# A linear-attention and two-layer MoE kernel: fourth own terms in another bank, one spin instead of two, outer products in column tiles of 32, a cast in two halves

## What was changed

The own terms of batch 3 go to a slice of `bank[2]` behind its outer product. The turn of batch 3 waits for the own terms of batch 2 only, and one spin stands ahead of it instead of two. The outer products of step 0 are computed by column tiles of 32 (32 and 16 rows of a head's 48), as in the later steps. ScalarE casts the first half of the high part of weight piece 0 ahead of its copy of the own terms of batch 3, and the second half where the whole was cast.

```diff
--- before.py
+++ after.py
@@ -243,7 +243,7 @@
 
         run_banks = [att[0], att[1], att[0], att[2]]
         first_scores = [bank[5:7], bank[0:2]]
-        first_sums = bank[7]
+        first_sums = [bank[7][:, 0:H]] * (B - 1) + [bank[2][:, DM:DM + H]]
         u_bank = bank[7][:, Q:Q + H]
         first_outer = [bank[2], bank[2], bank[2], bank[7]]
         first_keys = [bank[3], bank[3], bank[3], bank[7]]
@@ -771,6 +771,11 @@
                         act.wait_ge(w_mixed, 2 * q + 4)
                 nc.scalar.copy(in_order(w_chunk(w_hi, i), i), by_blocks(raw_view(i), i)).then_inc(whi_done, 1)
 
+            def whi_tiles(i, first, past):
+                part = slice(first * TILE_W, past * TILE_W)
+                act.wait_ge(*raw_landed(i))
+                return nc.scalar.copy(w_chunk(w_hi, i)[:, part], raw_view(i)[:, part])
+
             def mixed_whi(i):
                 k = (i - CHUNKS) // 2
                 act.wait_ge(w_mixed, 4 * k + 4)
@@ -786,7 +791,7 @@
                 if b > 0:
                     act.wait_ge(diag_done, b)
                 nc.scalar.copy(own.rearrange("p (q i) -> p i q", q=2),
-                               first_sums[:, 0:H].rearrange("p (i q) -> p i q", q=2)).then_inc(own_done, 1)
+                               first_sums[b].rearrange("p (i q) -> p i q", q=2)).then_inc(own_done, 1)
 
             def first_diagonal(b):
                 act.wait_ge(own_done, b + 1)
@@ -897,11 +902,12 @@
             first_keys_kept(2)
             first_middle_kept(2)
             first_diagonal(2)
+            whi_tiles(0, 0, 2)
             first_own(3)
             first_middle_kept(3)
             first_state(2)
             xhi(1, 1, 0, first_x[1])
-            whi(0)
+            whi_tiles(0, 2, 4).then_inc(whi_done, 1)
             first_keys_kept(3)
             xhi(2, 2, 0, first_x[2])
             xhi(3, 3, 0, first_x[3])
@@ -1394,19 +1400,11 @@
                             if i == PAIRS - 1:
                                 last.then_inc(scores_full, 1)
 
-            def outer(a, keys, pitch, v, into):
-                for h in range(H):
-                    q, i = h % 2, h // 2
-                    last = nc.tensor.matmul(into[ODD * q:ODD * q + D, i * D:(i + 1) * D],
-                                            keys[:, i * pitch + ODD * q:i * pitch + ODD * q + D],
-                                            v[:, h * D:(h + 1) * D], start=True, stop=True)
-                last.then_inc(outer_full, 1)
-
-            def outer_by_quarters(keys, v, into):
+            def outer_by_quarters(keys, pitch, v, into):
                 for h in range(H):
                     q, i = h % 2, h // 2
                     for rows in (slice(ODD * q, ODD * q + Q), slice(ODD * q + Q, ODD * q + D)):
-                        last = nc.tensor.matmul(into[rows, i * D:(i + 1) * D], keys[:, i * P + rows.start:i * P + rows.stop],
+                        last = nc.tensor.matmul(into[rows, i * D:(i + 1) * D], keys[:, i * pitch + rows.start:i * pitch + rows.stop],
                                                 v[:, h * D:(h + 1) * D], start=True, stop=True)
                 last.then_inc(outer_full, 1)
 
@@ -1446,7 +1444,7 @@
                         pe.wait_ge(masked, 2 * a + 2)
                         pe.wait_ge(tm_loaded[b % 2], 48 * taken(b, c))
                         pe.wait_ge(keys_moved[b % 2], 64 * taken(b, c))
-                        outer_by_quarters(keys_tok[b % 2], tm[:, 2, :], banks[2])
+                        outer_by_quarters(keys_tok[b % 2], P, tm[:, 2, :], banks[2])
                     if k == VALUES:
                         pe.wait_ge(xlo_done, a)
                         pe.wait_ge(scaled, 2 * (a - B) + 2)
@@ -1462,15 +1460,15 @@
                 pe.wait_ge(prod_done, b + 1)
                 if b == 0:
                     pe.wait_ge(u_kept, 2)
-                else:
+                elif b < B - 1:
                     pe.wait_ge(own_done, b)
                 for i in range(PAIRS):
-                    last = nc.tensor.matmul(first_sums[:, 2 * i:2 * i + 2], rk_prods[b % 2][:, i, :], u_cols[:, 2 * i:2 * i + 2], start=True, stop=True)
+                    last = nc.tensor.matmul(first_sums[b][:, 2 * i:2 * i + 2], rk_prods[b % 2][:, i, :], u_cols[:, 2 * i:2 * i + 2], start=True, stop=True)
                 last.then_inc(own_full, 1)
 
             def first_turn(b):
                 if b == B - 1:
-                    pe.wait_ge(own_done, B)
+                    pe.wait_ge(own_done, B - 1)
                 elif b > 0:
                     pe.wait_ge(kt_kept, b)
                 turn(b, first_kt[b], first_keys[b])
@@ -1485,7 +1483,7 @@
                 if b > 0:
                     pe.wait_ge(added, 2 * b)
                 pe.wait_ge(kt_kept, b + 1)
-                outer(b, kt_tok, KROWS, firsts[b][2], first_outer[b])
+                outer_by_quarters(kt_tok, KROWS, firsts[b][2], first_outer[b])
 
             def first_values(b):
                 v, scores, x_bank = firsts[b][2], a_sets[b % 2], first_x[b]
@@ -1545,7 +1543,7 @@
             first_outer_product(2)
             first_values(1)
             first_own(3)
-            spin_matmuls(odd, 2)
+            spin_matmuls(odd, 1)
             first_turn(3)
             first_raw_scores(3)
             first_values(2)
```

## The computation

```python
batch, n_heads, seq, head_dim = (4, 8, 768, 48)      # tokens 3072, d_model 384, d_ff 2048

def _attn_ref(r, k, v, w, u):
    state = zeros((B, H, D, D))
    for t in range(S):
        cur = einsum('bhd,bhe->bhde', u[None] * kt, vt)
        y[:, :, t] = einsum('bhd,bhde->bhe', rt, state + cur)
        state = wt[:, :, :, None] * state + einsum('bhd,bhe->bhde', kt, vt)

x = attention output, transposed and reshaped to (B * S, H * D)
h = x @ w_in;  g = h * clip(h + 3, 0, 6) / 6;  x = g @ w_out       # first layer
h = x @ w_in;  g = h * sigmoid(h);             out = g @ w_out     # second layer
```

## Where the time went without the edit

| | |
|---|---|
| time, median of 3 | 864.02 us (863.92 to 864.86) |
| profiled execution | 864.53 us, its span 862.8 us |
| TensorE busy | 856.4 us, 99% of the span |
| VectorE / ScalarE / GpSimd busy | 573.3 / 336.4 / 225.9 us |
| granted TensorE clock, mean | 1.0 |
| share of TensorE in the chain that ended last | 94% |

### Its profile

How to read it: one execution, slowest core, us unless ns; L and a number is a source line. 1 busy time by engine, 2 the same in 40 slices (tenths; PEclk the granted TensorE clock), 3 DMA queues, 4 the chain that set the end, 5 groups by cost and what they waited for, 6 DMA issues and landing times.

```text
span 862.8 us, 15443 instructions
## 1 busy us (share of the span) xinstructions
PE 856.4 (99%) x6005; PEld 704.6 (82%) x6005; DVE 573.3 (66%) x933; ACT 336.4 (39%) x572; POOL 225.9 (26%) x252
## 2 busy tenths in 40 slices
PE   9999999999999999999999999999999999999998
PEld 7888888888888888888888888888888888888886
DVE  8898687766776776555445676667775556755556
ACT  6743233333333333333344444436333335333332
POOL 2253335323352322232661410206030006000000
PEclk9999999999999999999999999999999999999999
DMA  9656444534352543310322211200400000200002
GB/s 277 185 153 167 97 129 112 135 85 122 83 116 77 143 100 83 97 50 2 147 73 74 74 38 37 74 1 1 123 24 1 1 0 1 74 1 0 1 1 73
DMA packets 76397, 65.33 MB, mean 76 GB/s; under 512 B 49104, under 2 KB 65328, under 8 KB 76336
## 3 DMA queue, kind: packets, MB, share of 16 engines
q1 hardware_dynamic: 73328, 58.99, 25.4%
q10 hardware_dynamic: 3008, 5.51, 1.8%
HBM read 50.85 MB, written 13.63 MB: 75 GB/s over the span
## 4 chain that ended last, share of the span: by engine, by line
PE 94%; DVE 3%; DMA 1%; issue 1%; SPq 1%; POOL 0%; ACT 0%; POOLq 0%; ACTq 0%; DVEq 0%
PE bank L1335 7%; PE bank L1607 7%; PE bank L1608 7%; PE bank L1606 7%; PE bank L1354 7%; PE bank L1587 7%; PE bank L1585 7%; PE bank L1358 7%; PE bank L1355 7%; PE bank L1586 7%; PE bank L1337 7%; PE bank L1336 7%; PE bank L1392 2%; PE bank L1419 1%; PE bank L1430 1%; DMA x<-w 1%
## 5 line engine op out<-in xcount | busy, mean ns | idle before, releaser
L758 ACT CAST g_hi<-g 128x512 fp32r<-128x512 f32 x188 | 116.8, 621 | 243.6 <-PE bank L1358 113.6
L1029 DVE TENSOR_TENSOR g_lo<-g,g_hi 128x512 fp32r<-128x512 f32 x188 | 149.7, 797 | 90.8 <-ACT g_hi L758 90.6
L1024 DVE SCALAR_TENSOR_TENSOR g<-g,bank 128x512 f32<-128x512 f32 x96 | 65.9, 686 | 117.0 <-ACT g L750 116.7
L750 ACT ACTIVATE g<-bank,half 128x512 f32<-128x512 f32 x96 | 66.2, 689 | 137.3 <-PE bank L1337 137.0
L1354 PE MATMUL bank<-g_hi,w_hi 128*128 128x512 f32 x288 | 112.6, 391 | 0.0
L1355 PE MATMUL bank<-g_lo,w_hi 128*128 128x512 f32 x288 | 112.1, 389 | 0.0
L1358 PE MATMUL bank<-g_hi,w_lo 128*128 128x512 f32 x288 | 112.1, 389 | 0.0
L1335 PE MATMUL bank<-x_hi,w_hi 128*128 128x512 f32 (+1 forms) x282 | 111.8, 396 | 0.2 <-DVE w_lo L1033 0.2
L1336 PE MATMUL bank<-x_lo,w_hi 128*128 128x512 f32 (+1 forms) x282 | 109.9, 390 | 0.0
L1337 PE MATMUL bank<-x_hi,w_lo 128*128 128x512 f32 (+1 forms) x282 | 109.8, 389 | 0.0
L1607 PE MATMUL bank<-g_lo,w_hi 128*128 128x512 f32 x276 | 107.6, 390 | 0.0
(11 more groups left out here) (206 smaller groups left out, 1483.5 us busy)
## 6 DMA issues: line engine op xcount, KB each, us to landing
x<-w SPq DMA_DIRECT2D x15, 768.0 KB, 4.4
unit_in<-rk_fm SPq DMA_DIRECT2D x21, 448.0 KB, 5.0
unit_in<-rkv_tm SPq DMA_DIRECT2D x20, 288.0 KB, 5.0
unit_in<-rkv_tm SPq DMA_DIRECT2D x40, 144.0 KB, 4.9
unit_in<-w_fm SPq DMA_DIRECT2D x22, 226.2 KB, 4.6
x_saved<-x ACTq DMA_DIRECT2D x6, 768.0 KB, 5.3
x<-x_saved SPq DMA_DIRECT2D x6, 768.0 KB, 5.7
passing<-tmp SPq DMA_DIRECT2D x16, 256.0 KB, 2.0
```

The costliest lines, as they stand in the source:

```text
L758: nc.scalar.copy(g_hi[:, p, :], g[:, p, :]).then_inc(ghi_done, 1)
L1029: nc.vector.tensor_tensor(g_lo[:, p, :], g[:, p, :], g_hi[:, p, :].bitcast(f32), ALU.subtract).then_inc(glo_done, 1)
```

## Forecast, written ahead of the run

TensorE, busy for 99% of the span, was taken as the bound. The spin's 0.49 us, cut to about 0.4 by the scores and 0.3 by the mask, with other terms costing nothing, gave 863.7 us, between 863.1 and 864.4.

## Timing with the edit

New time over old: 1.0081, so slower.

| | before | after |
|---|---|---|
| time, median of 4 | 864.27 us (863.92 to 864.86) | 871.84 us (870.87 to 872.75) |
| ratio, 95% interval | | 1.0081 (1.0069 to 1.0092) |
| profiled execution, its span | 864.53, 862.8 us | 870.87, 869.1 us |
| TensorE busy | 856.4 us | 858.2 us |
| mean granted clock | 1.0 | 0.998 |

The kernel is slower by 7.6 us. The forecast was 0.3 us less than the 864.02 us shown before the change.

The account below looks back on a forecast made before the run.

Parts of the forecast that it names:

- the spin's 0.49 us: Ahead of the fourth turn: one of two spins goes, 0.49 us less on TensorE, of which not all arrives.
- The fourth scores: Start at 22.89 us; they need VectorE's decayed queries, ready at 22.48 us, which leaves about 0.4 us to gain.
- GpSimd's diagonal: Needed by the fourth mask, ends at 23.73 us; so the mask can start near 23.8 us, 0.3 us earlier.
- the doubled outer products: Step 0: twice the instructions cost nothing, may give 0.1 us each; three of four stand where that is not passed on.
- Behind it TensorE is saturated and keeps the gain: After the beginning, from the first product with the weights on: TensorE keeps the whole gain of about 0.3 us.
- The rival that was named: ScalarE's half cast waits for the first weight piece, near 20 us, delaying diagonal, mask and values over a microsecond: 865.0 us.

Follow-up runs that it names:

- the two lengthened kernels of the change: The changed kernel with 27 short matmuls in place of two first spins, 866.75 us; the same with ScalarE's cast in three parts, 868.92 us.

## Review

### Why the prediction was wrong

**The main cause.** The change lost 7.6 us (871.84 against 864.27 us) because it moved code. Its outer products are twice as many matmuls, 128 instructions more, which with one spin and one wait less puts 123 more ahead of TensorE's loop over steps 2 and 3. The loop, 1605 instructions, then begins at 4060 instead of 3937 and touches eight blocks of 256 instead of seven, and at its second iteration TensorE must fetch its code again: 9 packets of the instruction queue from 255 to 345 us against 1, stalls of 1.01 and 1.86 us, and slower products behind them, 5.1 us together in the profile. With 33 idle products in place of two spins the kernel before, its loop at 4061, got the same stalls (868.32 us in the profiled execution, 868.3 to 881.0 us in all); with 100 instructions more still, at 4160, the changed kernel had none of them (866.75 us). With the outer products put back alone it took 865.55 us.

The second loss is ScalarE's: splitting the cast moved the first save of `x2` from its instruction 191 to 192, where issuing it takes 3.8 us instead of 0.4 and a gate comes late, 1.5 us in the profile. One more copy on ScalarE in the kernel before brought the same stall and cost 1.0 us (865.58 against 864.57 us). The two losses, less 0.3 us gained in the beginning, are the 6.3 us between the two profiled executions. The other 1.2 us of the 7.6 lie in executions without a profile and are not accounted for.

The Trainium skill, Runtime: NRT & Kernel Launch, "Instruction fetch mechanics", states that code is refilled in 16 KiB blocks of 256 instructions and that a taken branch to a page not at hand stalls for its fetch. The 16 KB packets of TensorE's queue agree with it, though the other engines' are of 8 KB; the stalls agree in kind, but stand 18 products behind the branch and not at it. By its other sentence, that the window is two pages, every iteration would fetch its code again; the kernel before fetched one packet where the loop has seven blocks, so the measurement decides against that for TensorE, and the page's 128 KiB for this engine, eight such blocks, fits the loops of seven blocks. That the loop of eight was fetched again needs a further reason; that one block is always fetched ahead is an inference here.

**Point by point.** That the spin's 0.49 us would not all arrive held: the spins took 0.54 instead of 0.97 us, the mask and the last cast came 0.20 us earlier where 0.3 was forecast, and the first product with weights started at 26.65 instead of 26.85 us in the profile. The path there is less sure than the number. The fourth scores were to start near 22.5 us and leave the mask to GpSimd's diagonal; they started at 22.64 us and ended at 23.80, behind the diagonal (23.75), and the mask followed at 23.88. The forecast did not name that the fourth turn itself needs VectorE's multiplied keys, ready at 21.90 us: the turn starts at 22.10 us, and at 22.04 where TensorE waited for them.

That the doubled outer products cost nothing where they stand held for three of the four, as for the first with 32 records in 0.54 us against 16 in 0.57; that they might give 0.1 us each did not show. The third held the stall of 0.46 us. Whether its doubled count brought it is not shown: five of the eight traces have a stall of 0.25 to 1.9 us at this same place, the 450th record of TensorE, whatever product stands there, and one of the five is the kernel before with one more copy on ScalarE, whose TensorE program is unchanged. In all five it ended 2.4 to 2.7 us after the first packet of TensorE's instruction queue began to move; the other three reached that record 2.4 to 5.0 us after it.

The step that failed is "Behind it TensorE is saturated and keeps the gain". A row of records back to back, 100% busy, was taken to mean that nothing ahead of it could reach it but a delay. The runs showed that it is busy only as long as its code is there: 5.1 us were lost in the middle of such a row, and where the code lies is set by the count of instructions ahead. The doubled count was seen and priced only by its duration.

The rival that was named, the half cast waiting for its weights, did not happen: the half cast ran at 20.62 us without a wait. The same line did cost 1.0 us, by being one instruction more.

Also wrong, though it cost less: the spin was treated as filler whose whole price is its duration. With both programs moved, the whole change took 865.61 us, 1.0 us more than the kernel before it, and a profiled execution of it (866.68 us) shows a hole of 0.42 us where the spin had been, and behind it about 3 us at the lower clock. That the hole brought the lower clock is argued from their order alone. Whether that hole is in most executions of the changed kernel, whose profiled one at 870.87 us was the fastest of four, was not measured. Nor was the change shown to be a gain in any whole run: its 0.2 to 0.3 us are seen in the beginning of one profile, and the kernel before with one more copy on ScalarE was 0.5 us late at the same point of its own.

### What to carry to other kernels

Count the instructions that a change adds or takes ahead of a loop, on every engine, not only their time: a loop nearly as long as the code store can hold may gain or lose a block by where it begins. When a small edit moves the time by more than the edit's own rows can, line up equal instructions of the two traces, find where their distance jumps, and read the waits put down to "issue" and the packets of the instruction queues there. Then test by moving the code alone, in both directions, with filler that computes nothing, and look at whether the filler changes the clock.

### What the runs showed of the hardware

The places tried for the 1605-instruction loop of TensorE behaved as seven blocks or eight would: 3932, 3937, 4156 and 4160 (seven) had one packet of q8 from 255 to 345 us and 23.6 to 23.7 us over the branch; 4060 and 4061 (eight) had 9 and 10 packets and 28.7 and 27.2 us. That seven blocks fit with one fetched ahead, and eight do not, is worked out from these and from the count of the programs; the exact border was not looked for.

On the first way through the code, too, TensorE can arrive before its instructions. Five traces have a stall put down to "issue" at TensorE's 450th record, between 17 and 21 us: 0.46 us after, 0.52 with the outer products put back, 0.25 with one more copy on ScalarE, 1.17 and 1.88 in the two lengthened kernels of the change. Each ended 2.4 to 2.7 us after the start of the first 16 KB packet of q8. The three traces without the stall reach this record 2.4 to 5.0 us after that start. What it costs therefore varies with when the packet moves, and this was not tested further.

ScalarE's save took 0.40 us at instruction 190 and 191, and 3.3 to 3.8 us at 192 and 193. In all five stalled profiles an 8 KB packet of instruction queue q14 began 1.4 to 1.9 us behind the save's start, within the stall (at 125.8 us after), right behind a microsecond in which the transfer engines were full (DMA share 0.99 to 1.15). In the three free ones the next such packet came 3.6 to 4.5 us behind it, when the save had long been issued. Why issuing the save holds ScalarE there, and how far behind 193 it goes, stays open.

The stall of TensorE can cost twice: in the changed kernel the products behind it ran 0.43 us apart at a mean granted clock of 0.83 over 10 us, in the moved kernel of before they ran at 0.23 us with the clock at 1.0, after nearly the same idling (2.9 and 3.1 us).
